# Later key and query turns in the boot, and half of the low-part weight splits moved to GpSimd

**Profiler page.** The page is one execution under the profiler, slowest core; times in us unless marked ns, Lnnn a source line. Parts: engine busy times, 40 slices in busy tenths (PEclk is TensorE's granted clock), DMA queues, the critical chain, the costliest instruction groups (busy, mean ns, idle before and its releaser), DMA issues.

```text
span 1041.8 us, 17676 instructions
## 1 busy us (share of the span) xinstructions
PE 996.1 (96%) x7112; PEld 938.6 (90%) x7112; DVE 448.0 (43%) x874; ACT 389.7 (37%) x983; POOL 59.1 (6%) x72
## 2 busy tenths in 40 slices
PE   5688999999999999999999999999999999999997
PEld 4478999999999999999999899998998998998996
DVE  4577666655656656556555431212112112112111
ACT  3556545454544445454445331212212212212211
POOL 2300121001210012100000000000000000000000
PEclk9989999999999999999999999999999999999999
DMA  8234330111301122101054310100100100100000
GB/s 197 66 116 131 73 89 18 45 42 42 86 20 33 46 52 75 30 20 41 8 173 122 119 57 1 61 1 1 61 1 1 61 2 1 61 1 1 31 1 31
DMA packets 99394, 52.48 MB, mean 50 GB/s; under 512 B 60944, under 2 KB 93424, under 8 KB 99312
## 3 DMA queue, kind: packets, MB, share of 16 engines
q1 hardware_dynamic: 98272, 51.06, 17.5%
q10 hardware_dynamic: 1040, 0.29, 0.1%
HBM read 41.89 MB, written 9.44 MB: 49 GB/s over the span
## 4 chain that ended last, share of the span: by engine, by line
PE 86%; ACT 7%; DVE 3%; issue 2%; DMA 1%; POOL 0%; ACTq 0%; DVEq 0%
PE bank L621 29%; PE bank L591 17%; PE bank L579 17%; PE bank L635 13%; ACT sml L673 2%; PE bank L495 2%; PE bank L501 2%; PE bank L547 2%; PE bank L530 1%; PE bank L540 1%; ACT smp L664 1%; PE bank L481 1%; ACT wx L723 1%; ACT kT L652 1%; PE bank L520 1%
## 5 line engine op out<-in xcount | busy, mean ns | idle before, releaser
L621 PE MATMUL bank<-x_hi,wx 128*128 128x384 f32 x1152 | 305.9, 336 | 6.5 <-DVE x_lo L895 4.0
L579 PE MATMUL bank<-wx 128*128 128x288 f32 x1536 | 231.2, 299 | 3.4 <-DVE wx L861 2.7
L591 PE MATMUL bank<-g_hi,wx 128*128 128x288 f32 x1024 | 232.1, 302 | 0.3 <-DVE o_sb L913 0.3
L621 PEld LDWEIGHTS bank<-x_hi,wx 128*128 128x128 f32 x1152 | 209.3, 188 | 12.0 <-issue 9.1
L579 PEld LDWEIGHTS bank<-wx 128*128 128x128 f32 x1536 | 212.0, 190 | 7.4 <-ACT wx L698 2.9
L621 PE MATMUL bank<-x_lo,wx 128*128 128x384 f32 x576 | 192.9, 335 | 0.0
L591 PEld LDWEIGHTS bank<-g_hi,wx 128*128 128x128 f32 x1024 | 171.5, 188 | 4.3 <-issue 1.0
L952 DVE TENSOR_TENSOR prod<-bank,a_sb 128x384 f32<-128x384 f32 x72 | 40.2, 558 | 306.8 <-ACT a_sb L792 306.8
L591 PE MATMUL bank<-g_lo,wx 128*128 128x288 f32 x512 | 151.6, 296 | 0.0
L792 ACT ACTIVATE a_sb<-bank 128x384 f32<-128x384 f32 x72 | 35.4, 492 | 300.4 <-PE bank L621 300.4
L635 PE MATMUL bank<-wx,p_hi 128*128 128x512 f32 x432 | 134.4, 392 | 0.0
(11 more groups left out here) (61 smaller groups left out, 827.9 us busy)
## 6 DMA issues: line engine op xcount, KB each, us to landing
vnat<-in_v SPq DMA_DIRECT2D x32, 144.0 KB
o_transposed<-o_sb SPq DMA_DIRECT2D x8, 576.0 KB, 3.4
o_raw<-o_transposed SPq DMA_DIRECT2D x6, 768.0 KB, 4.9
out<-y SPq DMA_DIRECT2D x18, 256.0 KB, 2.2
natq<-in_q SPq DMA_DIRECT2D x63, 72.0 KB, 2.1
natk<-in_k SPq DMA_DIRECT2D x31, 144.0 KB, 2.7
vwin<-in_v SPq DMA_DIRECT2D x64, 51.0 KB
raw<-in_moe_w_a SPq DMA_DIRECT2D x12, 256.0 KB, 3.1
```

Of the source, the lines that this page charges most:

```text
L579: mm = nc.tensor.matmul(HB[:, 0:HALF], wi(w, kd, f), xs(x, c % 2)[:, kd], start=(kd == 0 and j == 0), stop=(kd == KD - 1 and j == 2))
L591: mm = nc.tensor.matmul(ACC[o][:, 0:HALF], wo(w, f, o), g[:, slot % GB, :], start=(f == 0 and j == 0), stop=(f == F1 - 1 and j == 2))
L621: mm = nc.tensor.matmul(dst[:, 0:CH2], wab(w, f, j * KD + kd), x[:, kd, :], start=(kd == 0 and m == 0), stop=(kd == KD - 1 and m == 2))
```

**Old kernel.**

| | before |
|---|---|
| time, median of 3 | 1043.62 us (1043.5 to 1043.63) |
| profiled execution, its own time | 1043.62 us |
| its span | 1041.8 us |
| TensorE matmul busy | 996.1 us (96%) |
| VectorE busy | 448.0 us (43%) |
| ScalarE busy | 389.7 us (37%) |
| GpSimd busy | 59.1 us (6%) |
| mean granted TensorE clock | 0.996 |

**Reference program.**

```python
# q, k, v: 4 x 8 heads x 576 x 64
def _attn_ref(q, k, v):
    q_d, k_d, v_d = (t.reshape(B, H, S // 4, 4, D).mean(axis=3) for t in (q, k, v))
    out_up = np.repeat(softmax(scale * q_d @ k_d.T) @ v_d, 4, axis=2)
    mask = np.abs(pos[:, None] - pos[None, :]) < 4
    out_local = softmax(np.where(mask, scale * q @ k.T, -1e9)) @ v
    return out_up + out_local

def _moe_ref(x, w_in, w_out, s, b):       # 2304 x 512, d_ff 2048
    r = np.maximum(x @ w_in, 0.0)
    return (s * (r * r) + b) @ w_out

def _moe2_ref(x, w_a, w_b, w_out):        # 2304 x 512, d_ff 1536
    return ((x @ w_a) * (x @ w_b)) @ w_out
```

**Modification.** The boot becomes 34 ticks long, with six ticks between units for every step; the turns of keys and queries (transposition, copy, pooled sum), which had a skew of three ticks, follow the same skew. On ScalarE and VectorE they move up within a tick, and some steps of later units move by one tick. The low part of every second weight block (odd f) is computed on GpSimd instead of VectorE, with a semaphore for each parity. The order of the first loads changes.

```diff
--- before.py
+++ after.py
@@ -30,10 +30,9 @@
 SLOTS = NCH * F1
 PER_UNIT = 2 * F1 // PAIRS
 LEAD = 3
-BOOT_TICKS = 31
-TURN_SKEW = 3
-BOOT_SKEW = 5
-BOOT_BLOCK_TICKS = (-11, -7, -5, -3)
+BOOT_SKEW = 6
+BOOT_TICKS = 34
+BOOT_BLOCK_TICKS = (-14, -9, -5, -3)
 BOOT_BLOCKS = len(BOOT_BLOCK_TICKS)
 
 GB = 3
@@ -166,7 +165,8 @@
         vwin_in = [sem(f"vwin_in{j}") for j in range(SETS)]
         stage_in = [sem(f"stage_in{j}") for j in range(STAGES)]
         w_hi = sem("w_hi")
-        w_lo = sem("w_lo")
+        w_lo_even = sem("w_lo_even")
+        w_lo_odd = sem("w_lo_odd")
         k_turned = sem("k_turned")
         k_taken = sem("k_taken")
         q_turned = sem("q_turned")
@@ -299,10 +299,10 @@
 
             return max(u - 1, 0) if u <= PAIRS else u
 
-        def at_tick(g, boot_tick, tick, skew=BOOT_SKEW):
-
-
-            first = [u for u in range(PAIRS) if skew * u - BOOT_TICKS + boot_tick == g]
+        def at_tick(g, boot_tick, tick):
+
+
+            first = [u for u in range(PAIRS) if BOOT_SKEW * u - BOOT_TICKS + boot_tick == g]
             return first + [u for u in range(PAIRS, NU) if PER_UNIT * (u - PAIRS) - LEAD + tick == g]
 
         block = stack.enter_context(nc.Block())
@@ -355,7 +355,10 @@
                 j = f % STAGES
                 if f >= STAGES:
                     sp.wait_ge(w_hi, f - STAGES + 1)
-                    sp.wait_ge(w_lo, f - STAGES + 1)
+                    if (f - STAGES) % 2 == 0:
+                        sp.wait_ge(w_lo_even, (f - STAGES) // 2 + 1)
+                    else:
+                        sp.wait_ge(w_lo_odd, (f - STAGES) // 2 + 1)
                 src = w_in.rearrange("(k p) f -> p k f", p=P)[:, :, f * P:(f + 1) * P]
                 sp.dma_start(stage(f)[:, 0:KD * P].rearrange("p (k c) -> p k c", k=KD), src).then_inc(stage_in[j], 16)
                 sp.dma_start(stage(f)[:, KD * P:BLK1], w_out[f * P:(f + 1) * P, :]).then_inc(stage_in[j], 16)
@@ -372,23 +375,23 @@
             sp.dma_start(mask[:, GW], mask_in[:, NW - 1]).then_inc(mask_in_sem, 16)
             load_k(1)
             load_q(1)
+            load_v(0)
+            load_vwin(0)
             load_k(2)
             load_q(2)
+            load_v(1)
+            load_block1(0)
+            load_vwin(1)
             load_k(3)
             load_q(3)
-            load_v(0)
-            load_vwin(0)
-            load_v(1)
-            load_vwin(1)
-            load_block1(0)
+            load_block1(1)
             load_v(2)
             load_vwin(2)
-            load_block1(1)
+            load_block1(2)
             load_v(3)
             load_vwin(3)
             sp.dma_start(s_col[:], s.partition_broadcast(P)).then_inc(sb_in, 16)
             sp.dma_start(b_col[:], b.partition_broadcast(P)).then_inc(sb_in, 16)
-            load_block1(2)
             load_q(4)
             load_block1(3)
             load_vwin(4)
@@ -552,10 +555,10 @@
             def attention(g):
                 for u in at_tick(g, 12, 7):
                     values(u)
-                for u in at_tick(g, 0, -5, TURN_SKEW):
+                for u in at_tick(g, 0, -5):
                     if leads(u):
                         turn_k(u)
-                for u in at_tick(g, 1, -4, TURN_SKEW):
+                for u in at_tick(g, 1, -4):
                     turn_q(u)
                 for u in at_tick(g, 3, 0):
                     scores(u)
@@ -570,7 +573,10 @@
                     if f == 0:
                         pe.wait_ge(ptl_taken, PAIRS)
                     pe.wait_ge(w_hi, f + 1)
-                    pe.wait_ge(w_lo, f + 1)
+                    if f % 2 == 0:
+                        pe.wait_ge(w_lo_even, f // 2 + 1)
+                    else:
+                        pe.wait_ge(w_lo_odd, f // 2 + 1)
                 for kd in range(KD):
                     if f == 0:
                         pe.wait_ge(x_hi, KD * c + kd + 1)
@@ -698,23 +704,23 @@
                 nc.scalar.activation(xs(HI, c % 2)[:, p], xf[:, u % 2], ACT.Copy).then_inc(x_hi, 1)
 
             def attention(g):
-                for u in at_tick(g, 13, 7):
+                for u in at_tick(g, 13, 8):
                     take_up(u)
-                for u in at_tick(g, 14, 8):
+                for u in at_tick(g, 14, 9):
                     split_x_hi(u)
                 for u in at_tick(g, 12, 6):
                     take_pooled(u)
                 for u in at_tick(g, 11, 6):
                     take_local(u)
+                for u in at_tick(g, 1, -5):
+                    if leads(u):
+                        take_k(u)
+                for u in at_tick(g, 2, -4):
+                    take_q(u)
                 for u in at_tick(g, 6, 2):
                     exp_local(u)
                 for u in at_tick(g, 8, 3):
                     exp_pooled(u)
-                for u in at_tick(g, 1, -5, TURN_SKEW):
-                    if leads(u):
-                        take_k(u)
-                for u in at_tick(g, 2, -4, TURN_SKEW):
-                    take_q(u)
 
             def split_w_hi(f):
                 if f == 9:
@@ -862,28 +868,28 @@
                                         ALU.subtract).then_inc(x_lo, 1)
 
             def attention(g):
-                for u in at_tick(g, 14, 7):
+                for u in at_tick(g, 14, 8):
                     take_values(u)
                 for u in at_tick(g, 15, 9):
                     split_x_lo(u)
+                for u in at_tick(g, 1, -4):
+                    if leads(u):
+                        sum_k(u)
+                for u in at_tick(g, 2, -3):
+                    sum_q(u)
                 for u in at_tick(g, 4, 0):
                     minima(u)
                 for u in at_tick(g, 8, 3):
                     weigh_local(u)
                 for u in at_tick(g, 9, 4):
                     weigh_pooled(u)
-                for u in at_tick(g, 1, -4, TURN_SKEW):
-                    if leads(u):
-                        sum_k(u)
-                for u in at_tick(g, 2, -3, TURN_SKEW):
-                    sum_q(u)
 
             def split_w_lo(f):
-                if f == 9:
+                if f == 10:
                     dve.wait_ge(o_taken, PAIRS)
                 dve.wait_ge(w_hi, f + 1)
                 nc.vector.tensor_tensor(block1(LO, f), stage(f), block1(HI, f).bitcast(f32), ALU.subtract)\
-                  .then_inc(w_lo, 1)
+                  .then_inc(w_lo_even, 1)
 
             def split_w2_lo(f):
                 dve.wait_ge(w2_hi, f + 1)
@@ -921,7 +927,7 @@
             dve.wait_ge(mask_in_sem, 32)
             for g in range(-BOOT_TICKS, 0):
                 attention(g)
-                if g in BOOT_BLOCK_TICKS:
+                if g in BOOT_BLOCK_TICKS and BOOT_BLOCK_TICKS.index(g) % 2 == 0:
                     split_w_lo(BOOT_BLOCK_TICKS.index(g))
             dve.wait_ge(sb_in, 32)
             for slot in range(SLOTS):
@@ -932,7 +938,7 @@
                 square(slot)
                 attention(2 * slot + 1)
                 split_g_lo(slot)
-                if c == 0 and f + BOOT_BLOCKS < F1:
+                if c == 0 and f + BOOT_BLOCKS < F1 and f % 2 == 0:
                     split_w_lo(f + BOOT_BLOCKS)
                 if c == NCH - 1:
                     if 1 <= f <= KD:
@@ -983,13 +989,25 @@
                     if leads(u):
                         sum_v(u)
 
+            def split_w_lo(f):
+                if f == 9:
+                    pool.wait_ge(o_taken, PAIRS)
+                pool.wait_ge(w_hi, f + 1)
+                nc.gpsimd.tensor_tensor(block1(LO, f), stage(f), block1(HI, f).bitcast(f32), ALU.subtract)\
+                  .then_inc(w_lo_odd, 1)
+
             for j in range(SETS):
                 nc.gpsimd.memset(kits[j]["vwin"][0:HALO, 0], 0.0).then_inc(vwin_clear, 1)
             for g in range(-BOOT_TICKS, 0):
                 attention(g)
+                if g in BOOT_BLOCK_TICKS and BOOT_BLOCK_TICKS.index(g) % 2 == 1:
+                    split_w_lo(BOOT_BLOCK_TICKS.index(g))
             for slot in range(SLOTS):
+                c, f = divmod(slot, F1)
                 attention(2 * slot)
                 attention(2 * slot + 1)
+                if c == 0 and f + BOOT_BLOCKS < F1 and f % 2 == 1:
+                    split_w_lo(f + BOOT_BLOCKS)
 
 
 # ---- launch: one core; inputs and outputs as the reference has them ----
```

**Predicted.** TensorE bounds the whole kernel, but in the boot a chain of waits across all engines does. Boot 2, block split 1 and later splits 0 sum to 3 us less, 1043.6 to 1040.6 us, range 1037.5 to 1045.0.

**Effect.**

| | before | after |
|---|---|---|
| time, median | 1043.56 us | 1088.54 us |
| profiled span | 1041.8 us | 1086.9 us |
| TensorE matmul busy | 996.1 us (96%) | 1001.5 us (92%) |
| VectorE busy | 448.0 us | 447.1 us |
| GpSimd busy | 59.1 us | 76.4 us |

What follows compares the result with a forecast made beforehand.

Steps and rivals of the forecast that it cites:

- The boot: Before the feed-forward loop: a six-tick skew between attention units was to make the boot end 2 us sooner.
- three hand-overs: Boot: pooled weights to GpSimd would no longer wait for VectorE's next minima, about 2 us less in each.
- the turns of keys and queries with their sums: Boot: standing between one unit's values and another's scores, estimated to cost 3 us, in two hand-overs.
- The block split leaving the chain: Boot, at 54.90 us: a 1.22 us split on the chain leaves VectorE for GpSimd, 1 us sooner.
- Later splits: Six more blocks to GpSimd after the boot: TensorE nearly full at 60 to 80 us, engines slow each other, zero gain.
- Its 7 us for a split: GpSimd block split at the slowed pace, 2.4 times 2.9 us, used in the case for a slower kernel.
- The way to the other side: Boot and first chunk: slowed GpSimd splits hold normalise_pooled and TensorE, turns cost 3 us twice: 1047 us; slower 0.21.

**Why the prediction was wrong.**

**The main cause.** The prediction expected 3 us less; measured were 45 us more. The step that failed is its list of what the change moves: its sum had terms for the boot, for one block split leaving the chain of waits and for the later splits (2 + 1 + 0 us), and none for the steps of later units that move by a tick, which it thus put at nothing without a reason. The one that matters is the tick of `take_values` on VectorE, 7 to 8, which holds for 28 units in the loop (in the boot its tick stays 14). Tick 8 of one unit is tick 0 of the next, the very tick of its scores, and in VectorE's list it stands behind the square of that slot. The square needs the relu of the matmuls up, and the scores need `take_values`, which frees their PSUM bank. So TensorE finishes the matmuls up and waits for relu, square and values before it may begin the scores: 1.5 us a unit, 42.7 us in sum against 3.6 before.

This was shown from both sides. With three ticks put back the changed kernel took 1040.98 us instead of 1088.54. The kernel before with the three ticks later took 1084.17 us, and with VectorE's one tick alone 1086.06 us (a single run). With the changed ticks kept and the matmuls down put in front of the scores on TensorE, it took 1055.99 us.

**Where the 47.6 us lie.** The traces with and without the ticks put back are 45.8 us apart (1041.1 and 1086.9 us); the rest is that the traced execution of the former was one of its longer ones. From 140 to 560 us the windows give TensorE 419.7 us of work with the ticks back and 385.1 us without: 34.6 us, 23 units at 1.5 us. From 60 to 140 us it is 74.9 against 66.9 us, 8.0 us, with four waits for the values that sum to 7.8 us. Three of them are 2.0 to 2.1 us long, because GpSimd's block split holds the square that stands ahead of the values: 1.05 to 1.14 us for a square instead of 0.52. Here the two parts of the change work on each other. The late tick costs less in the same stretch of the kernel before (74.2 to 69.8 us, 4.3): there no split on GpSimd holds the square, the four waits are 1.5 us each, and 1.7 us of such waits were in the kernel before already. The 3.2 us left of the 45.8 are not accounted for.

**The boot, predicted to end 2 us sooner.** This failed. The prediction took about 2 us (VectorE's minima) out of each of three hand-overs of the pooled weights to GpSimd, and put 3 us for the turns of keys and queries with their sums into two; three times 2 less 3, once or twice, is 3 or 0 and not its 2. In the kernel after, GpSimd's normalisation starts 2.1 and 2.4 us sooner for the first two units (18.26 and 28.72 us), but 0.1 us later for the third (40.19 against 40.07) and 2.4 us later for the fourth (48.83 against 46.42). Ahead of the third the chain reads:

```profile
32.33 1.17 PE bank L471 x6
33.52 0.66 ACT kT L658
34.21 0.75 DVE pooledk L814
...
36.58 0.71 DVE stat L847
...
37.54 0.79 DVE sml L853
38.33 1.13 DVE wx L891
...
40.19 0.67 POOL smp L983
```

The transposition of the keys, the copies and the two sums come to 3.3 us in this one hand-over, and on top of them the normalisation of the local weights (1.7 us) and a block split (1.13 us) stand in VectorE's list ahead of the pooled weights: this second part had no term in the sum. So the time that was to leave was refilled. The matmuls up of slot 1 start at 60.54 us instead of 59.65 in the kernel after, and at 61.94 us with the ticks back and all splits on VectorE. That last kernel took 1044.19 us against 1043.63 (ratio 1.0005, interval 0.9996 to 1.0015). It differs from the kernel before in the boot, the loads and the order of steps within a tick, and it makes up most of its later start: from 140 us on TensorE works 419.7 of 420 us, against 417.9 before, where its matmuls waited 1.8 us for ScalarE's copy of the keys. In the new order that copy stands ahead of the exponentials of its tick. That the order does it was read from the traces and not tried alone.

**The block split leaving the chain, predicted at 1 us.** This was right: of two kernels that differ only in the engine of the odd splits, the one with GpSimd starts the matmuls up of slot 1 1.4 us sooner (60.56 against 61.94 us).

**Later splits, predicted at zero because the engines slow each other.** Too low, by about 1 us. With the ticks back, the odd splits on GpSimd gain 3.2 us by the medians (1044.19 to 1040.98 us) and 2.2 us between executions with the same mean granted clock, 0.994; the two traces, both at 0.994, are 2.3 us apart, so about 0.9 us beside the 1.4 at the start. The slowing is real: 0.79 to 2.59 us for VectorE's product of the local weights. After slot 0 has begun, six splits of 1.22 us leave VectorE, and in the trace with the ticks back three products pay 1.8 us each and two squares 0.6 us each. A fourth product pays 1.8 us in the boot. The Trainium skill, "SBUF — State Buffer", section "Who interferes with whom", says that a VectorE instruction with two SBUF inputs and a GpSimd instruction that reads SBUF exclude each other, and the later one waits for the whole of the other. The trace agrees: the product, which takes 0.79 us alone, ends 0.65 us after the split does. The prediction had instead stretched both engines' times in proportion, from a product that took 1.44 us "beside GpSimd's 1.95 us". That pairing was misread: the 1.95 us instruction had ended at 42.02 us when the product began at 42.44. It overlapped GpSimd's next instruction, a sum of values, and ended 0.65 us after that one too (43.88 against 43.23 us):

```profile
41.97 1.26 POOL L967 TENSOR_TENSOR vnat<-vnat 72x512 f32<-72x512 f32 x1
```

Its 7 us for a split did not occur: a split took 2.4 us, near the 2.9 that it had worked out from the elements.

**How near the number was.** With the three ticks put back, the rest of the change gave 1040.98 us, next to the predicted 1040.6. That is luck: the boot, which was to bring 2 of the 3 us, ended later; what made up for it were, beside the block split, the later splits and shorter waits inside the loop, both counted at nothing.

**The way to the other side.** The prediction named splits ahead of the pooled normalisation on GpSimd, and the turns, with 1047 us. That was not what happened: with the ticks back, splits and turns together come out 2.6 us below the kernel before.

**What to carry to other kernels.**

When engines run fixed lists, read every number in the diff that sets an instruction's place, for the steady loop as well as for the part that the change seems to be about: one tick cost 1.5 us or more in each of 27 waits. For each moved producer ask which instruction now stands ahead of it in its own engine's list, and whether that one waits for the consumer's engine; if so the two engines take turns instead of overlapping, unless the waiting engine has other work in front. Work moved to GpSimd paid here (2.2 us at the same clock) although a clash holds a VectorE instruction up until GpSimd's has ended: one moved split was on the chain.

**What the runs showed of the hardware.**

- VectorE's product of two SBUF tiles (96x612) takes 0.79 us alone and 2.59 us when it starts 0.48 us into a GpSimd split of 2.42 us; the reduction at 79.30 us, which overlaps the same split in its last 0.2 us, keeps 0.78 us. The product ends 0.65 us after the split.
- VectorE's square (128x288, two of its inputs the same SBUF tile) takes 0.52 us alone and 1.05 to 1.14 us when it starts 1.6 us into such a split; it ends 0.3 us after the split.
- GpSimd subtracts 128x1024 float32 in 2.4 us where VectorE takes 1.22 us.
- The granted TensorE clock falls from 60 to 80 us in every kernel here, after a boot in which TensorE is little over half busy: to 0.88 before (12.0 of 20 us busy from 40 to 60, where it was 0.94), to 0.91 after (12.4; and 0.91 again from 80 to 100 us), and to 0.76 with the ticks back (11.2). The mean mixes the two levels, 2.4 and 1.2 GHz: 0.76 is 9.6 us of the 20 at the lower one, 0.88 is 4.8. The kernel with the ticks back is the fastest all the same.
- Executions of one kernel differ with it: with the ticks back, four at a mean clock of 0.996 or 0.997 took 1040.3 to 1041.1 us, two at 0.994 took 1042.9 and 1043.0; of the kernel before, ten at 0.996 took 1043.3 to 1043.9 us, five at 0.994 or 0.995 took 1044.5 to 1044.9. The kernel after does not show it (1088.69 us at 0.996, 1086.93 to 1088.6 at 0.994). For a gain of 2 or 3 us it pays to look at the clock of the executions compared.
